# Partial results added to the output in memory by accumulating transfers

**Profile.** One profiled execution on the slowest core, in us unless ns is written; L12 is line 12 of the kernel. 1 busy time (PEld: TensorE's weight loads), 2 busy tenths in 40 slices (PEclk: granted clock), 3 DMA queues, 4 the chain that ended last, 5 costly groups with the idle time before them and its releaser, 6 DMA issues.

```text
span 1324.3 us, 25209 instructions
## 1 busy us (share of the span) xinstructions
PE 1296.7 (98%) x9792; PEld 1161.9 (88%) x9792; DVE 691.7 (52%) x1213; ACT 556.4 (42%) x1147; POOL 251.8 (19%) x333
## 2 busy tenths in 40 slices
PE   6999999999999999999999999999999999999998
PEld 4898899888988997899889889998989999999997
DVE  7759246824863455755545644543643443434434
ACT  4533333423333435655545545444633333333332
POOL 5412111210221145500000000003920111001110
PEclk9999999999999999999999999999999999999999
DMA  9224302420431149444455435327623553245521
GB/s 317 65 74 127 121 1 73 129 88 2 112 97 44 42 134 312 157 176 175 136 191 203 152 132 191 140 82 276 235 83 156 207 207 121 102 192 207 196 90 49
DMA packets 107537, 185.20 MB, mean 140 GB/s; under 512 B 46432, under 2 KB 54752, under 8 KB 107168
## 3 DMA queue, kind: packets, MB, share of 16 engines
q1 hardware_dynamic: 96624, 148.19, 33.2%
q0 software_dynamic: 10800, 35.40, 7.1%
HBM read 112.77 MB, written 70.78 MB: 139 GB/s over the span
## 4 chain that ended last, share of the span: by engine, by line
PE 91%; DVE 4%; ACT 1%; DMA 1%; issue 1%; POOL 1%; SPq 0%; DVEq 0%; ACTq 0%
PE ps L1212 20%; PE ps L1213 19%; PE ps L1214 19%; PE ps L1394 9%; PE ps L1393 9%; PE ps L1392 9%; PE ps L1254 1%; PE ps L1229 1%; DMA qk_in<-in_qkv 1%; PE ps L1239 1%; PE ps L1383 1%; PE ps L1371 1%; POOL c1w L724 1%; PE ps L1314 1%; PE ps L1356 1%
## 5 line engine op out<-in xcount | busy, mean ns | idle before, releaser
L1392 PE MATMUL ps<-u_items,c1w 128*128 128x256 f32 x848 | 240.4, 283 | 1.2 <-POOL c1w L724 1.2
L1394 PE MATMUL ps<-u_items,c1w 128*128 128x256 f32 x848 | 240.4, 284 | 0.0
L1393 PE MATMUL ps<-u_items,c1w 128*128 128x256 f32 x848 | 240.3, 283 | 0.0
L1212 PE MATMUL ps<-c,hid 128*128 128x512 f32 x576 | 228.9, 397 | 0.0
L1213 PE MATMUL ps<-c,hid 128*128 128x512 f32 x576 | 227.2, 394 | 0.0
L1214 PE MATMUL ps<-c,hid 128*128 128x512 f32 x576 | 224.5, 390 | 0.0
L1147 DVE TENSOR_TENSOR prods<-prods 128x512 f32<-128x512 f32 x72 | 52.3, 727 | 266.5 <-ACT prods L957 266.5
L1392 PEld LDWEIGHTS ps<-u_items,c1w 128*128 128x128 f32 x848 | 162.2, 191 | 11.7 <-POOL c1w L724 1.6
L1393 PEld LDWEIGHTS ps<-u_items,c1w 128*128 128x128 f32 x848 | 162.2, 191 | 9.2
L1394 PEld LDWEIGHTS ps<-u_items,c1w 128*128 128x128 f32 x848 | 162.2, 191 | 0.0
L1214 PEld LDWEIGHTS ps<-c,hid 128*128 128x128 f32 x576 | 108.3, 188 | 24.9
(11 more groups left out here) (145 smaller groups left out, 2789.8 us busy)
## 6 DMA issues: line engine op xcount, KB each, us to landing
items_d<-u_items SPq DMA_DIRECT2D x63, 512.0 KB, 3.5
u_items<-items_d SPq DMA_DIRECT2D x43, 512.0 KB, 9.2
qk_in<-in_qkv SPq DMA_DIRECT2D x36, 512.0 KB, 4.0
late_items<-items_d SPq DMA_DIRECT2D x20, 512.0 KB, 11.7
zx_raw<-x SPq DMA_DIRECT2D x36, 256.0 KB, 3.3
xu<-x SPq DMA_DIRECT2D x36, 256.0 KB, 2.9
u_d<-xu SPq DMA_DIRECT2D x36, 256.0 KB, 3.3
part_d<-o_sb POOLq DMA_DIRECT2D x36, 256.0 KB, 2.7
```

The costliest lines, as they stand in the source:

```text
L1212: nc.tensor.matmul(outs, lh, rh, start=first, stop=False)
L1392: nc.tensor.matmul(o, hi, u[:, 0, c], start=first and c == 0, stop=False, skip_group_check=True)
L1393: nc.tensor.matmul(o, hi, u[:, 1, c], start=False, stop=False, skip_group_check=True)
L1394: last = nc.tensor.matmul(o, lo, u[:, 0, c], start=False, stop=stop and c == 1, skip_group_check=True)
```

**Starting point.**

| what | value |
|---|---|
| time, median of 3 executions | 1324.61 us (1323.87 to 1324.68) |
| profiled execution | 1325.99 us, span 1324.3 us |
| TensorE matmul busy | 1296.7 us, 98% of the span |
| VectorE busy | 691.7 us, 52% |
| ScalarE busy | 556.4 us, 42% |
| GpSimd busy | 251.8 us, 19% |
| moved by transfers | 185.20 MB, mean 140 GB/s |
| TensorE share of the chain that ended last | 91% |

**Reference program.**

```python
def _moe2_ref(x, U, V, w_ch1, w_ch2):      # x: 8 x 576 x 512
    xt = x.transpose(0, 2, 1)
    h = xt @ U @ V                          # rank 32
    u = x + h.transpose(0, 2, 1)
    ch = np.maximum(u @ w_ch1, 0.0) @ w_ch2 # 512 -> 2048 -> 512
    return (u + ch).astype(np.float32)
```

**Modification.** The buffers `u_d` and `part_d` go. `u` is stored straight to the output; in both passes ScalarE copies the finished banks to `o_sb`, and GpSimd's queue issues a transfer that adds `o_sb` to the output in memory. A tile of `out` is so written once and added to twice, each transfer waiting for the one before it. VectorE's `add_part` and `drain` go, and the loads of the stored products (`load_items`) no longer stand behind the output stores in SyncE's queue.

```diff
 def act_slot(k):
-    if 1 <= b <= NB and s < 2:
+    if 1 <= b and s < 2:
         extra[3 if s == 0 else 1] += [("drain", 4 * (b - 1) + 2 * s), ("drain", 4 * (b - 1) + 2 * s + 1)]
...
-    if k > 0:
+    if 0 < k <= UNITS:
         steps += [("h21", k - 1), ("hcc", k - 1)]
     steps += extra[0]
+    if k >= UNITS:
+        steps += extra[1] + extra[3]
...
 def dve_slot(k):
-    if b > NB:
-        if s == 0:
-            after += [("drain", 4 * (b - 1)), ("drain", 4 * (b - 1) + 1)]
-        elif s == 1:
-            before += [("drain", 4 * (b - 1) + 2), ("drain", 4 * (b - 1) + 3)]
-    if b >= NB and s == 2 and k < UNITS:
-        before += [("add_part", 4 * b + j) for j in range(4)]
...
             def store_u(b, j):
                 sp.wait_ge(u_ready, 4 * b + j + 1)
-                sp.dma_start(u_d[4 * b + j], xu[:, j]).then_inc(u_stored[j], 16)
+                sp.dma_start(out[(4 * b + j) // T, (4 * b + j) % T], xu[:, j]).then_inc(u_stored[j], 16)
...
             load_items(NB + 1)
-            for b in range(NB, 2 * NB):
-                for j in range(4):
-                    sp.wait_ge(drained_1, 4 * (b - NB) + j + 1)
-                    sp.dma_start(out[(4 * (b - NB) + j) // T, (4 * (b - NB) + j) % T], o_sb[:, j]).then_inc(out_stored[j], 16)
-                    if j == 0 and b + 2 < 2 * NB:
-                        load_items(b + 2)
+            for b in range(NB + 2, 2 * NB):
+                load_items(b)
             for j in range(4):
-                sp.wait_ge(out_stored[j], 16 * NB)
+                sp.wait_ge(out_added[j], 16 * 2 * NB)
...
-            def store_part(b, j):
-                pool.wait_ge(drained_0, 4 * b + j + 1)
-                pool.dma_start(part_d[4 * b + j], o_sb[:, j]).then_inc(part_stored[j], 16)
-
-            def load_part(b, j):
-                n = b - NB
-                if n == 0:
-                    pool.wait_ge(turned, NT)
-                    pool.wait_ge(u_stored[j], 16 * NB)
-                    pool.wait_ge(item_lo, ITEMS * NB)
-                else:
-                    pool.wait_ge(drained_1, 4 * (n - 1) + j + 1)
-                pool.wait_ge(part_stored[j], 16 * (n + 1))
-                pool.dma_start(xu[:, j], u_d[4 * n + j]).then_inc(u_landed[j], 16)
-                pool.dma_start(partial[:, j], part_d[4 * n + j]).then_inc(part_landed[j], 16)
+            def add_out(b, j):
+                n = 4 * (b % NB) + j
+                pool.wait_ge(drained, 4 * b + j + 1)
+                pool.wait_ge(u_stored[j], 16 * (b % NB + 1))
+                if b >= NB:
+                    pool.wait_ge(out_added[j], 16 * (b - NB + 1))
+                pool.dma_start(out[n // T, n % T], o_sb[:, j], accum_op=ALU.add).then_inc(out_added[j], 16)
...
             def drain(n):
                 b, j = n // 4, n % 4
                 act.wait_ge(ch2_done, 16 * b + (14 if j < 2 else 16))
                 if b >= 1:
-                    act.wait_ge(part_stored[j], 16 * b)
-                nc.scalar.copy(o_sb[:, j], ps[:, j]).then_inc(drained_0, 1)
+                    act.wait_ge(out_added[j], 16 * b)
+                nc.scalar.copy(o_sb[:, j], ps[:, j]).then_inc(drained, 1)
...
-                    elif step == "add_part":
-                        n, j = a // 4 - NB, a % 4
-                        dve.wait_ge(u_landed[j], 16 * (n + 1))
-                        dve.wait_ge(part_landed[j], 16 * (n + 1))
-                        nc.vector.tensor_tensor(xu[:, j], xu[:, j], partial[:, j], ALU.add).then_inc(part_added, 1)
-                    elif step == "drain":
-                        n, j = a // 4 - NB, a % 4
-                        dve.wait_ge(part_added, 4 * n + j + 1)
-                        dve.wait_ge(ch2_done, 16 * (a // 4) + (14 if j < 2 else 16))
-                        if n == 0:
-                            dve.wait_ge(part_stored[j], 16 * NB)
-                        else:
-                            dve.wait_ge(out_stored[j], 16 * n)
-                        nc.vector.tensor_tensor(o_sb[:, j], ps[:, j], xu[:, j], ALU.add).then_inc(drained_1, 1)
...
                 if b == 0:
                     pe.wait_ge(y_copied, T * PAIRS)
-                elif b <= NB:
-                    pe.wait_ge(drained_0, 4 * (b - 1) + tiles)
                 else:
-                    pe.wait_ge(drained_1, 4 * (b - 1 - NB) + tiles)
+                    pe.wait_ge(drained, 4 * (b - 1) + tiles)
```

More of the change, by code:

```diff
@@ L386, in program @@
         raw = put("raw", [P, KC, 2 * NW], F32, place["ws_h"])
-        partial = put("partial", [P, 4, DM], F32, place["ws_h"])
         t1_sb = put("t1_sb", [P, 2, NW], F32, end["raw"])
@@ L418, in x_tile @@
             return xT[:, part, :, t * P:(t + 1) * P].rearrange("p h (c q) -> p c h q", c=2)
-        u_d = nc.dram_tensor("u_d", (NT, P, DM), F32, kind="Internal").ap()
-        part_d = nc.dram_tensor("part_d", (NT, P, DM), F32, kind="Internal").ap()
         items_d = nc.dram_tensor("items_d", (NB, ITEMS, P, 2, 2, NW), F32, kind="Internal").ap()
@@ L455, in program @@
             round_done evicted uu_done cc_done c21_done h11_done hcc_done h21_done l11_done lcc_done l21_done
-            ch2_done drained_0 part_added drained_1""".split()
+            ch2_done drained""".split()
         sm = {n: sem(n) for n in names}
@@ L464, in program @@
         xu_landed = [sem(f"xu_landed{n}") for n in range(4)]
-        u_landed = [sem(f"u_landed{n}") for n in range(4)]
         u_stored = [sem(f"u_stored{n}") for n in range(4)]
-        part_stored = [sem(f"part_stored{n}") for n in range(4)]
-        part_landed = [sem(f"part_landed{n}") for n in range(4)]
         item_stored = [sem(f"item_stored{n}") for n in range(ITEMS)]
         item_landed = [[sem(f"item_landed{side}_{n}") for n in range(4)] for side in range(2)]
-        out_stored = [sem(f"out_stored{n}") for n in range(4)]
+        out_added = [sem(f"out_added{n}") for n in range(4)]
         (ident_zero, ident_ready, half_ready, pe_waited, sp_waited, rem_zero, weights_rounded, weights_ready,
@@ L481, in program @@
          round_done, evicted, uu_done, cc_done, c21_done, h11_done, hcc_done, h21_done, l11_done, lcc_done, l21_done,
-         ch2_done, drained_0, part_added, drained_1) = [sm[n] for n in names]
+         ch2_done, drained) = [sm[n] for n in names]
         block = ctx.enter_context(nc.Block())
@@ L752, in _ @@
                 for j in range(4):
-                    store_part(b, j)
+                    add_out(b, j)
             combine_c1(4)
@@ L758, in _ @@
                 low_c1(n)
[L759 to L764, removed]
+            for b in range(NB - 1, 2 * NB):
                 for j in range(4):
-                    load_part(b, j)
+                    add_out(b, j)
         @block.scalar
@@ L996, in _ @@
                 item_step(0, e)
-            for k in range(UNITS + 1):
+            for k in range(UNITS + 2):
                 slot(k)
@@ L1203, in _ @@
                 item_step(0, e)
-            for k in range(UNITS + 2):
+            for k in range(UNITS + 1):
                 slot(k)
```

**Outcome.** The kernel now needs 0.78% more time.

The changed kernel takes 1334.58 us (median of 4 executions, 1333.83 to 1336.81) against 1324.64 us before: a ratio of 1.0078, 95% interval 1.0063 to 1.0092, 9.9 us slower. The prediction was 1326.4 us.

What follows compares the result with a forecast made beforehand. TensorE was taken to bound both passes of the last stage, so only the end would change: -0.1 + 0.2 + 0.4 + 1.4 = about +1.9 us on the 1324.3 us span. Forecast 1326.4 us, range 1324.3 to 1329.0 us.

Steps and rivals of the forecast that it cites:

- the sum for the end: After the last matmul: copies -0.1, GpSimd's issue +0.2, landing +0.4, fetching the destination +1.4, about +1.9 us in all.
- The prediction's own way to a slower time: At the end: accumulating at a fraction of the store rate, last four transfers queueing, 5 us later, 1329.5 us; slower 0.32.
- Only the end changes: Both passes of the last stage: TensorE shows no idle time ahead of its product groups, so only the end moves.
- whether a buffer would come free in time: In the passes: an accumulating transfer has a whole block, some 40 us, before its buffer is wanted again.
- Work taken from VectorE and from the transfers: Last stage: 36 additions each of partial results and u, and transfers saved, free engines that nobody waits for; no gain.
- ScalarE's copies: PSUM in the passes still comes free in time: a copy takes 0.59 us against 0.65 us for VectorE's addition.

**Why the prediction was wrong.**

**The main cause.** The kernel is 9.9 us slower, and about 8 of these are so because its last transfers are now issued by GpSimd: the program does not end before GpSimd's queue has gone through its closing drain (the instruction with which a queue ends), and that ends 9.4 to 11.0 us after the queue's last transfer was issued (six traces). It does not take an addition in memory: with plain stores of the last four tiles issued by GpSimd in the old kernel, the time rose by 7.9 us. With only the last four tiles given back to VectorE and SyncE in the new one, it fell by 7.6 us, and the stretch from the last matmul to the end from 12.45 to 4.0 us, since GpSimd's drain then ended at 1298.2 us, 24 us before TensorE. The other 2 us are a stall at the turn of the two passes, told below.

**The step that failed** is the sum for the end. The prediction forecast 1326.4 us, all of the rise of 1.9 us at the end: it replaced the last store's issue and landing by those of an accumulating transfer (+0.2, +0.4 and an estimate of +1.4 us, less 0.1 for the copies) and took the last landing for the end. It had no term for GpSimd's closing drain, which ended at 1334.9 us, 3.8 us after SyncE had seen all additions land (by 1331.1 us). The drain stood in the trace of the kernel before, 10.97 us from 1287.5 us on, where TensorE's work hid it; the prediction had not looked at it.

The same sum was also too small for the landing itself. An accumulating transfer took GpSimd 0.86 to 1.21 us to issue at the end (0.54 had been put down) and landed in 5.7 us in the median, against 2.1 for the stores before; in all, the landing came 4.7 us later behind the last matmul, where 1.9 had been summed. The prediction's own way to a slower time, additions at a fraction of the store rate, the last four queueing behind one another and the end 5 us later, is in the trace: the four kept the 16 transfer engines busy for 7.4 us (61.9% of the 12 us from 1320 us on), four plain ones issued by GpSimd for 2.8 us (23.2% of the 12 us from 1318 us on in that run). It was the right mechanism for the landing and right in size, but the drain covered it. The Trainium skill, in "DMA: Bandwidth & Descriptors", section "SWDGE vs HWDGE vs iDMA", says that accumulating during a transfer is open to GpSimd's software queue alone; by that rule the change could not add the last tiles from any other queue, and no run here tried one.

**"Only the end changes" was nearly right, and cost about 2 us.** The prediction asked whether a buffer would come free in time, which it did, and not what the transfers would slow down on the 16 engines that all queues share. The four additions that ran beside the reload at the turn of the passes took twice the engine time of plain stores (22.8% against 10.3% of the engines' time in the same 25 us), and the weight load beside them landed in 14.5 us in place of 11.4. ScalarE waited 6.1 us for it in place of 3.2, and TensorE, which had never waited there, stood for 2.03 us and then ran at half its clock (0.50 granted). With these four issued later the load took 8.8 us and the wait was gone; over 10 executions each, this was worth 2.05 us (1326.95 to 1324.90 us) where VectorE and SyncE finished the last block as before. The Trainium skill, same page, section "Issuing engines are not separate DMA queues", says that transfers of all issuing engines interleave on the same 16 engines; the trace agrees, by the three landing times of 8.8, 11.4 and 14.5 us.

**What was right.** Work taken from VectorE and from the transfers was worth nothing, since TensorE did not wait for them: with both losses taken out the kernel kept 64 of the 72 additions in memory as they were, and took 1324.90 us against 1324.70, a ratio of 0.9998 estimated from all executions (0.9988 to 1.0007). ScalarE's copies were as good as VectorE's additions at freeing PSUM: outside the turn TensorE shows no new wait in the two passes.

**What stays open.** What GpSimd's queue does in its drain after all its transfers have landed (7.3 us in the run with plain stores) is not in the trace, nor why the drain varies from 9.4 to 11.0 us. How much of the stall at the turn is the wait and how much the clock is not settled either: in the profiled execution of the changed kernel TensorE waited 2.03 us and its clock fell, in that of the kernel with the last block finished as before it waited 1.5 us and its clock stayed at 1.00. In the changed kernel itself, issuing the four additions later moved the median by 0.9 us only, in four executions each, which is not clear of the noise.

**What to carry to other kernels.**

Look in the trace for the closing drain of every queue, the hidden ones too: moving the last transfer of a program to GpSimd's queue cost 8 us here with plain stores, and giving only the last block back to SyncE's queue took that much off the kernel with additions. Before adding costlier transfers to a queue that nobody waits for, look at what else is under way on the shared engines just then, and how much slack the load beside them has (here 3.2 us of waiting by ScalarE was hidden and 6.1 us was not). An engine that nobody waits for is worth nothing when relieved: with the end and the stall mended, VectorE's work had fallen from 691.7 to 650.9 us and the time was that of the kernel before.

**What the hardware showed that was not expected.**

GpSimd's closing drain took 9.41, 9.78, 9.87, 10.41, 10.84 and 10.97 us in six kernels, counted from about its last transfer's issue, whether those transfers were plain stores that landed in 2.4 us, loads in about 6 us or additions in 4.6 to 5.7 us; SyncE's took 7 ns. Accumulating 256 KB tiles from SBUF into memory cost GpSimd 0.94 us to issue (median) against 0.54 for a plain one, and four of them at the end of the program, with nothing beside them, landed in 5.7 us against 2.4.
